# Gate rows of an mLSTM kernel in four parts, and the first two groups' query-key products ahead of their log-weights

## The diff under test

The four gate parts have 128, 128, 256 and 256 columns. A part takes 7 VectorE steps instead of 9: decay and source rows stand in one tile `g_ab`, so that one ScalarE copy makes the rounded part of both, and i - m is formed by GpSimd. The loads of the gates are cut in three, chunk 0 first; the roles are loaded first on ScalarE's queue and two of the loads there move to SyncE's. VectorE makes the first R and L patterns; GpSimd takes the clearing of `kq` 0 and VectorE that of `kq` 1. The warm-up has 4 matmuls instead of 7. `products` stands before `log_weights` for groups 0 and 1. For batch 1, three ScalarE copies of 768 columns become one.

```diff
-WARM_UP = 7
+WARM_UP = 4
-GATE_PARTS = [(0, 2 * CH), (2 * CH, 4 * CH), (4 * CH, S)]
-PART_OF = [0, 0, 1, 1, 2, 2]
+GATE_PARTS = [(0, CH), (CH, 2 * CH), (2 * CH, 4 * CH), (4 * CH, S)]
+PART_OF = [0, 1, 2, 2, 3, 3]
+HI_ROWS = 64 + GR
-GATE_AT = {1: (0,), 2: (1, 2), 3: (3, 4, 5), 4: (6,), 5: (7, 8)}
+GATE_AT = {1: (0, 1, 2, 3, 4, 5, 6), 2: (7,), 3: (8, 9, 10), 4: (11,), 5: (12, 13)}
...
+            load_gates(0)
             load_qk(0)
+            load_gates(1)
             load_kv(0)
+            load_qk(1)
+            load_gates(2)
+            sp.dma_start(sel_raw[:, :, :].rearrange("p g m -> p (g m)"), a["sel"]).then_inc(ld_sel, 16)
             load_o(0)
-            load_qk(1)
             load_kv(1)
...
             for n in range(2):
+                products(n)
                 log_weights(n)
-                products(n)
...
             def gates_hi(part):
+
                 cols = slice(*GATE_PARTS[part])
-                if part == 0:
-                    act.wait_ge(ab_zero, 2)
                 act.wait_ge(gate_step, gates_at(part, 4))
-                act.activation(AB[0][0:H, cols], g_A[0:H, cols], ACT.Copy).then_inc(ah_done, 1)
-
-            def sources_hi(part):
-                cols = slice(*GATE_PARTS[part])
-                act.wait_ge(gate_step, gates_at(part, 7))
-                act.activation(AB[0][64:64 + H, cols], f32(g_bh[0:H, cols]), ACT.Copy).then_inc(ab_hi, 1)
+                act.activation(AB[0][0:HI_ROWS, cols], g_ab[0:HI_ROWS, cols], ACT.Copy).then_inc(ab_hi, 1)
...
                 if n == 0:
+                    gates_hi(1)
                     select()
-                if n == 0:
+                if n == 1:
+                    spread(1)
                     gate(0)
-                if n == 1:
-                    gates_hi(1)
                 if n == 2:
-                    sources_hi(1)
+                    gates_hi(2)
                 if n == 5:
-                    gates_hi(2)
-                if n == 6:
-                    sources_hi(2)
+                    gates_hi(3)
                 if n == 7:
-                    act.activation(g_ah[32:32 + H, :], g_A[32:32 + H, :], ACT.Copy).then_inc(ah_done, 1)
-                    act.activation(AB[1][0:H, :], g_A[32:32 + H, :], ACT.Copy).then_inc(ab_hi, 1)
-                    act.activation(AB[1][64:64 + H, :], f32(g_bh[32:32 + H, :]), ACT.Copy).then_inc(ab_hi, 1)
+                    act.activation(AB[1][0:HI_ROWS, :], g_ab[0:HI_ROWS, :], ACT.Copy).then_inc(ab_hi, 1)
...
-            dve.memset(kq[:, 0].rearrange("p r a t -> p (r a t)"), 0.0).then_inc(clear[0], 1)
+            dve.memset(kq[:, 1].rearrange("p r a t -> p (r a t)"), 0.0).then_inc(clear[1], 1)
             dve.memset(eps[:, :], 1e-6)
-            dve.wait_ge(ld_gates, 16)
+            dve.wait_ge(ld_roles, 16)
+            dve.tensor_copy(R[:, 0], roles[:, 0:4].unsqueeze(2).to_broadcast([P, 4, CH])).then_inc(rl_ready[0], 1)
+            dve.tensor_copy(L[:, 0], roles[:, 4:6].unsqueeze(2).to_broadcast([P, 2, CH])).then_inc(rl_ready[0], 1)
...
+                    dve.wait_ge(im_done, part + 1)
+                    dve.tensor_tensor(g_ab[64:HI_ROWS, cols], g_im[:, cols], g_ab[0:GR, cols],
+                                      ALU.subtract).then_inc(gate_step, 1)
                 elif step == 5:
-                    ready(5)
-                    dve.tensor_tensor(g_i[:, cols], g_i[:, cols], g_A[:, cols], ALU.subtract).then_inc(gate_step, 1)
+                    ready(4)
+                    dve.wait_ge(ab_hi, part + 1)
+                    dve.tensor_tensor(AB[0][32:32 + H, cols], g_ab[0:H, cols], f32(AB[0][0:H, cols]),
+                                      ALU.subtract).then_inc(gate_step, 1)
                 elif step == 6:
-                    ready(6)
-                    dve.tensor_copy(g_bh[:, cols], g_i[:, cols]).then_inc(gate_step, 1)
-                elif step == 7:
...
+                    dve.tensor_tensor(AB[0][96:96 + H, cols], g_ab[64:64 + H, cols], f32(AB[0][64:64 + H, cols]),
                                       ALU.subtract).then_inc(gate_step, 1)
...
             spread_rows(0)
-            spread_rows(1)
+            for step in range(3):
+                gate_rows(1, step)
...
-            dve.wait_ge(ld_gates2, 16)
-            for step in range(4):
-                gate_rows(1, step)
             for n in range(NG // 2):
                 scores(n)
                 if n == 0:
-                    for step in range(4, 9):
+                    for step in range(3, 7):
                         gate_rows(1, step)
+                    spread_rows(1)
                 rest(n)
                 for step in GATE_AT.get(n, ()):
-                    gate_rows(2, step)
+                    gate_row(step)
...
+            pool.memset(kq[:, 0].rearrange("p r a t -> p (r a t)"), 0.0).then_inc(clear[0], 1)
             pool.memset(g_reset[:, :], 1.0).then_inc(reset_ready, 1)
...
+            def gate_sources(part):
+                cols = slice(*GATE_PARTS[part])
+                pool.wait_ge(gate_step, gates_at(part, 0))
+                pool.tensor_tensor(g_im[:, cols], g_i[:, cols], g_m[:, cols], ALU.subtract).then_inc(im_done, 1)
```

More of the change, by code:

```diff
@@ L246, in build @@
     sem = nc.alloc_semaphore
-    ld_gates, ld_gates2, ld_const, ld_sel = sem("ld_gates"), sem("ld_gates2"), sem("ld_const"), sem("ld_sel")
+    ld_gates, ld_const, ld_sel = [sem(f"ld_gates{n}") for n in range(3)], sem("ld_const"), sem("ld_sel")
+    ld_roles = sem("ld_roles")
     ld_o = [sem("ld_o0"), sem("ld_o1")]
@@ L264, in build @@
     Upart_done = sem("Upart_done")
[L265 to L268, removed]
+    gate_step, reset_ready, ea_ready, ab_hi, im_done = (
+        sem("gate_step"), sem("reset_ready"), sem("ea_ready"), sem("ab_hi"), sem("im_done"))
+    const_ready, mask_done, zero_ready, ab_zero = (
+        sem("const_ready"), sem("mask_done"), sem("zero_ready"), sem("ab_zero"))
+    rl_ready = [sem("rl_ready0"), sem("rl_ready1")]
     clear = [sem("clear0"), sem("clear1")]
@@ L292, in build @@
     ln_step, std_done, un_done = sem("ln_step"), sem("std_done"), sem("un_done")
-    GATES = 10 + 9 * 2 + 2
+    GATES = 7 * len(GATE_PARTS)
     def gates_at(part, n):
-        return n + 1 if part == 0 else 10 + 9 * (part - 1) + n
+        return 7 * part + n + 1
     def p_bank(n):
@@ L388, in _, with load_gates @@
         def _(sp):
[L389 to L390 removed]
+            def load_gates(n):
+                cols = (slice(0, CH), slice(CH, 2 * CH), slice(2 * CH, S))[n]
+                sp.dma_start(g_fi[:, :, cols], a["fi"][:, :, cols]).then_inc(ld_gates[n], 16)
             def load_qk(cc):
@@ L476, in _ @@
             load_o(1)
+            sp.dma_start(turned_rows[:, :], a["turned"]).then_inc(ld_rows, 16)
             load_piece(sp, 0)
@@ L1121, in gate_rows @@
                 if step == 0:
+                    if part < 3:
+                        dve.wait_ge(ld_gates[part], 16)
                     dve.tensor_tensor_scan(g_m[:, cols], g_f[:, cols], g_i[:, cols],
@@ L1124, in gate_rows @@
                                            ALU.add, ALU.max).then_inc(gate_step, 1)
-                    if part == 0:
[L1126 to L1137, removed]
+                elif step == 1:
+                    ready(0)
+                    dve.tensor_tensor(g_x[:, lag], g_f[:, lag], g_m[:, prev], ALU.add).then_inc(gate_step, 1)
+                elif step == 2:
+                    ready(1)
+                    dve.tensor_tensor(g_x[:, lag], g_x[:, lag], g_m[:, lag], ALU.subtract).then_inc(gate_step, 1)
+                elif step == 3:
+                    ready(2)
+                    if part == 0:
+                        dve.wait_ge(reset_ready, 3)
+                        dve.wait_ge(ab_zero, 1)
+                    dve.tensor_tensor_scan(g_ab[0:GR, cols], g_reset[:, cols], g_x[:, cols], 0.0, ALU.mult,
@@ L1158, in _, with gate_row @@
-            for step in range(9):
+                    dve.tensor_tensor(AB[0][96:96 + H, cols], g_ab[64:64 + H, cols], f32(AB[0][64:64 + H, cols]),
+                                      ALU.subtract).then_inc(gate_step, 1)
+            def gate_row(n):
+                gate_rows(2 + n // 7, n % 7)
+            for step in range(7):
                 gate_rows(0, step)
@@ L1503, in _ @@
         def _(pool):
+            pool.memset(kq[:, 0].rearrange("p r a t -> p (r a t)"), 0.0).then_inc(clear[0], 1)
             pool.memset(g_reset[:, :], 1.0).then_inc(reset_ready, 1)
-            for b in range(B):
-                pool.memset(f32(AB[b][:, :]), 0.0).then_inc(ab_zero, 1)
-                if b == 0:
-                    pool.wait_ge(reset_ready, 1)
-                    pool.memset(g_reset[:, :].rearrange("p (c t) -> p c t", t=CH)[:, :, 0:1],
-                                0.0).then_inc(reset_ready, 1)
-            pool.memset(kq[:, 1].rearrange("p r a t -> p (r a t)"), 0.0).then_inc(clear[1], 1)
+            pool.wait_ge(reset_ready, 1)
```

(12 more changed lines are left out.)

55 lines of the change are left out of this document (20 added, 35 removed).

## The program it belongs to

```python
def _attn_ref(q, k, v, i_gate, f_gate, o_gate):        # B, H, S, D = 2, 8, 768, 40
    for t in range(S):
        m_new = np.maximum(f_gate[:, :, t] + m, i_gate[:, :, t])
        f_stab = np.exp(f_gate[:, :, t] + m - m_new)
        i_stab = np.exp(i_gate[:, :, t] - m_new)
        m = m_new
        C = f_stab * C + i_stab * outer(v_t, k_t)
        n = f_stab * n + i_stab * k_t
        y[:, :, t] = sigmoid(o_t) * (C @ q_t) / max(|n . q_t|, 1)

def reference(...):
    x = _attn_ref(...)        # (2, 768, 320)
    x = _moe_ref(x, ...)      # token mixing MLP and channel MLP 320 -> 1536 -> 320
    return _moe2_ref(x, ...)  # 2-D Fourier mixing, layer norm, channel MLP 320 -> 1280 -> 320
```

## Baseline

| | |
|---|---|
| time, median of 3 | 369.14 us (369.01 to 369.37) |
| profiled execution, its own time | 368.92 us |
| its span | 367.0 us |
| PE busy | 358.5 us (98%) |
| DVE, ACT, POOL busy | 194.4, 152.4, 129.2 us |
| chain that ended last, by engine | PE 90%, DVE 4%, ACT 3%, issue 2%, DMA 1% |
| DMA moved | 34.36 MB |

### One profiled run, no edit

The page is one execution under the profiler, slowest core; times in us unless marked ns, Lnnn a source line. Parts: engine busy times, 40 slices in busy tenths (PEclk is TensorE's granted clock), DMA queues, the critical chain, the costliest instruction groups (busy, mean ns, idle before and its releaser), DMA issues.

```text
span 367.0 us, 6131 instructions
## 1 busy us (share of the span) xinstructions
PE 358.5 (98%) x2339; PEld 347.4 (95%) x2339; DVE 194.4 (53%) x423; ACT 152.4 (42%) x323; POOL 129.2 (35%) x128
## 2 busy tenths in 40 slices
PE   8899999999999999999999999999999999999996
PEld 3788898999999999999999999999999999999996
DVE  7878764555343352144951686447934784431321
ACT  4678798889573232011341244505305302320310
POOL 6248878988988000010035300734414100000000
PEclk9999999999999999999999999999999999999999
DMA  7968999862434000003032100614051101001001
GB/s 155 249 178 227 239 297 280 208 192 55 147 99 138 20 0 0 20 28 121 1 109 71 56 0 8 226 54 162 2 161 38 36 2 54 0 20 36 1 18 38
DMA packets 18753, 34.36 MB, mean 94 GB/s; under 512 B 2637, under 2 KB 7893, under 8 KB 18725
## 3 DMA queue, kind: packets, MB, share of 16 engines
q1 hardware_dynamic: 17652, 32.40, 31.4%
q0 software_dynamic: 352, 1.31, 1.3%
q10 hardware_dynamic: 720, 0.27, 0.3%
HBM read 29.35 MB, written 4.62 MB: 93 GB/s over the span
## 4 chain that ended last, share of the span: by engine, by line
PE 90%; DVE 4%; ACT 3%; issue 2%; DMA 1%; ACTq 0%; DVEq 0%
PE ps L722 32%; PE ps L699 25%; PE ps L582 5%; PE ps L702 4%; PE ps L701 4%; PE ps L658 3%; PE ps L831 3%; PE ps L636 3%; PE ps L558 2%; PE ps L675 2%; PE ps L567 2%; PE ps L592 2%; PE ps L807 1%; PE ps L538 1%; PE ps L555 1%
## 5 line engine op out<-in xcount | busy, mean ns | idle before, releaser
L1015 ACT ACTIVATE h_hi<-ps 128x384 fp32r<-128x384 f32 x88 | 43.2, 491 | 117.9 <-PE ps L702 117.8
L1262 DVE SCALAR_TENSOR_TENSOR h_lo<-ps,h_hi 128x384 fp32r<-128x384 f32 x88 | 48.8, 555 | 54.5 <-ACT h_hi L1015 54.1
L1268 DVE TENSOR_TENSOR xt<-ps,xt 128x320 f32<-128x320 f32 x24 | 11.8, 490 | 65.6 <-PE ps L722 65.6
L722 PE MATMUL ps<-ch_hi,h_hi 128*128 128x320 f32 x144 | 45.1, 313 | 0.0
L722 PE MATMUL ps<-ch_hi,h_lo 128*128 128x320 f32 x144 | 44.5, 309 | 0.0
L722 PE MATMUL ps<-ch_lo,h_hi 128*128 128x320 f32 x144 | 44.5, 309 | 0.0
L722 PE MATMUL ps<-m_hi,h_hi 128*128 128x320 f32 x120 | 37.3, 311 | 0.0
L722 PE MATMUL ps<-m_hi,h_lo 128*128 128x320 f32 x120 | 37.1, 309 | 0.0
L722 PE MATMUL ps<-m_lo,h_hi 128*128 128x320 f32 x120 | 37.1, 309 | 0.0
L699 PE MATMUL ps<-uT_hi,ch_hi 128*128 128x384 f32 x96 | 32.5, 338 | 0.3 <-DVE xt L1444 0.3
L699 PE MATMUL ps<-uT_lo,ch_hi 128*128 128x384 f32 x96 | 32.1, 335 | 0.0
(11 more groups left out here) (165 smaller groups left out, 867.8 us busy)
## 6 DMA issues: line engine op xcount, KB each, us to landing
ch_raw<-in_ch SPq DMA_DIRECT2D x11, 384.0 KB, 6.2
vk<-in_vk SPq DMA_DIRECT2D x12, 328.0 KB, 4.9
raw<-in_kq SPq DMA_DIRECT2D x16, 240.0 KB, 3.6
m_raw<-in_m SPq DMA_DIRECT2D x11, 320.0 KB, 4.5
kq<-in_kq SPq DMA_DIRECT2D x16, 192.0 KB, 5.5
og<-in_o SPq DMA_DIRECT2D x12, 160.0 KB, 5.2
x_scratch<-xt SPq DMA_DIRECT2D x12, 160.0 KB, 2.2
out<-xt SPq DMA_DIRECT2D x12, 160.0 KB, 1.8
```

The lines of the kernel that those rows point to most:

```text
L722: mm = pe.matmul(bank, h[hx][:, f, i * P:(i + 1) * P], w[wx][:, f], start=(f == 0 and hx == 0 and wx == 0), stop=(f == FCH[k] - 1 and hx = ...
L1015: act.activation(h[0][:, f], h_bank(k, f), ACT.Relu).then_inc(hhi_done, 1)
L1262: dve.scalar_tensor_tensor(out=h[1][:, f], in0=h_bank(k, f), scalar=0.0, in1=f32(h[0][:, f]), op0=ALU.max, op1=ALU.subtract).then_inc(hlo_ ...
L1268: dve.tensor_tensor(xt[:, tile], o_bank(n), xt[:, tile], ALU.add).then_inc(o_done, 1)
```

## Measured

Run time went up by 1.3%.

The changed kernel takes 374.62 us (median of 6 runs, 372.40 to 375.62) against 369.26 us for the kernel before in the same comparison (369.01 to 369.97). The ratio is 1.0132, with a 95% interval of 1.0099 to 1.0164: 5 us slower, where 1.2 us faster was forecast. The six runs differ much more among themselves than those of before, and they do so with their mean granted TensorE clock: 0.995 in the fastest (372.40 us), 0.991 in the next (373.12 us), 0.986 in the other four (374.43 to 375.62 us). The profiled execution took 375.27 us with a span of 373.5 us; TensorE is busy for 361.6 us, 3.1 more than before.

A forecast was written before the change was run, and what follows sets the result against it. The first 14 us were taken as bound by latency of VectorE's gate chain through to the value product, then TensorE almost without idle time. Terms -0.7 - 0.2 - 0.3 = -1.2 us gave 367.9 us, range 366.6 to 369.5.

The forecast's parts named there:

- The start: Shorter first gate part: first L x R product about 1.6 us earlier, first value product nearly 3 us earlier.
- The step that failed: Seven 256-column steps between S of groups 1 and 2 take 3.4 us; 0.7 us gain left at group 3.
- The ScalarE term: Later, two ScalarE copies of 0.84 us go: at most 0.2 us gained there, about as much in neighbouring stretches.
- The rival that was named: Shorter warm-up, more waiting: TensorE's clock falls, some 3 us of work doubles, about 371 us; slower by over 0.2%: 0.18.

## Review

### Why the prediction was wrong

The changed kernel takes 374.62 us where the kernel before takes 369.26; forecast were 367.9 us and a range of 366.6 to 369.5. The main cause: in the queues of ScalarE and VectorE, which they work through in order, the change puts operations that wait ahead of ones that TensorE needs. TensorE stands idle for them at 12, 20 and 31 us (up to 60 us it waits 6.4 us in all, before 2.9), and behind the idle stretches at 12 and 31 us its granted clock falls (0.58 at 14 to 18 us, 0.57 at 36 to 42 us; the lower of its two levels is 1.2 GHz, the upper 2.4). The largest share hangs on one ScalarE copy at 31 us: with that copy alone moved the kernel took 370.94 us. How much is the clock's was measured by useless matmuls in all three stretches, with no order changed: 371.37 us. Each kernel set against the kernel before of its own comparison, the loss went from 5.4 to 2.7 us. So about half of it is the clock's, and half, 2.7 us, the waits'. Filling the stretch at 31 us alone gave nearly as much (371.84 us).

**The start was right in outcome.** The prediction held that making the first part of the gate rows 128 instead of 256 columns long would bring the first value product nearly 3 us earlier. It came at 10.76 instead of 13.39 us. The first L x R product was to come 1.6 us earlier and came 0.7 us earlier (8.86 instead of 9.59): the chain lasted the foreseen 3.0 us but began 0.5 us later, since VectorE's new copy of the roles into R took 1.45 us. The value product gained far more, because S of group 0 was held back by gate rows before and no longer is.

**The step that failed is the one from there to group 3.** The prediction had seven steps of the 256-column part between S of groups 1 and 2 cost 3.4 us, and 0.7 us of gain left at group 3. In the trace these steps begin at 13.54 and end at 19.75 us: 6.2 us. The sum of durations left out the round trip to ScalarE (0.8 us from the end of the source step to the next step, in which the copy also waited for an exponential in front of it), and two of the steps took 1.25 and 1.28 us instead of 0.42 beside GpSimd operations. Log-weights of group 2 came 0.8 us earlier (13.51 instead of 14.28) where 1.3 was forecast, and S of group 3 came at 24.01 instead of 22.43 us, 1.6 us later instead of 0.7 earlier. Nor is this only a matter of order. In a kernel with the orders mended (above all ScalarE's late copy moved, the exponentials of groups 1 and 3 ahead of what stood before them, three of the seven steps put behind S of group 2), S of group 3 still comes at 22.95 us. Before, the rows of chunks 2 and 3 were begun at 10.16 us and R of chunk 2 at 16.63; in the changed kernel they begin at 13.54, because chunk 1's own rows come first, and R of chunk 2 starts at 19.78 us (19.31 with the orders mended). The 2.6 us at the start were borrowed from chunk 2.

**The ScalarE term had the wrong sign.** The prediction counted two copies of 0.84 us less and at most 0.5 us of gain from them. What it didn't look at was where the copies now stand. The one for the last part waits for a VectorE step that comes after group 4; the copy of before at that place waited for an earlier one. ScalarE stood for 3.77 us, and with it the exponential of group 6 and the mask copy behind it; TensorE idled for 2.4 us, and its clock was at the lower level from about 34 to 41 us. Moving that one copy behind the exponential of the next group took the time from 374.62 to 370.94 us, the loss from 5.4 to 2.3 us (each against the kernel before of its comparison): more than half of it hangs on one place in one queue.

**The rival that was named came true by another way.** The prediction gave 371 us for the case that a shorter warm-up and more waiting bring the lower clock. Waiting brought it, the warm-up did not: with 7 warm-up matmuls in the changed kernel the time was 376.11 us, and with 4 in the kernel before 368.61 against 368.68. And it came twice, not once: the granted clock was 0.58 at 14 to 18 us and 0.57 at 36 to 42 us. The early fall is the one nearest to what the prediction feared, and it seems to cost nothing: in two kernels with the same code up to 24 us the log-weights of group 4 began at 20.97 us with it and at 20.94 without, because TensorE had to wait for ScalarE there in either case. The one that costs is the late one, which the prediction did not foresee. It priced the lower clock at some 3 us, and the clock's part was measured at about that (2.7 to 3.25 us), but at another place and by another cause, so the agreement is luck. A query-key product of four matmuls took 1.91 us at the lower level and 1.02 at the upper. The Trainium skill, page "TensorE: Matmul & The Clock Gate", section "What's actually happening", says that the lower clock is the default and that activity lifts it; that no fall is left in four of six runs (mean clock 0.999 or 1.00) when the three idle stretches are filled agrees with it.

**Products ahead of log-weights: no gain seen.** With the old order put back in the kernel with the orders mended, the first value product came 0.55 us later (11.21 instead of 10.66 us), and the time was 369.48 against 369.68 us.

**What stays open.** With the orders mended the kernel takes 369.68 us, 0.22% more than before (interval 0.11 to 0.33%), and with the idle stretch at 12 us filled as well 369.48 (0.05 to 0.27%). No version of the changed kernel beat the kernel before. Part of the rest is the clock (with the stretch filled, the runs in which it held took 368.69 to 369.33 us); whether a better placing of the last part's steps would win the remainder was not settled, since both placings tried ran into the VectorE stall told below. The new order of the loads, i - m on GpSimd and the single copy for batch 1 were not tried by themselves.

### What to carry to other kernels

When work is cut finer to start sooner, follow the second and third chunk through each in-order queue and not only the first: list for each engine what stands in front of the operation that the bottleneck engine needs next, and on what that waits. A sum of durations is a lower bound for a block that hands over to another engine and back. Price an idle stretch of TensorE twice, once as a wait and once as work at the lower clock behind it; useless matmuls in the gap tell the two apart without touching any order, if every gap is filled: with one filled, the clock can fall behind the next.

### What the runs showed of the hardware

A VectorE operation that began while GpSimd worked through operations without a pause could be held for most of that run: 0.68 us became 3.72 and 3.79 us for a two-operand multiplication, which ended within the fifth GpSimd operation, and four one-operand operations together took 5.45 us and a scan 6.32 us, which ended about with the run or 0.5 us behind it. A wait that kept GpSimd idle until the VectorE operation was done brought it back to 0.68 us, and the kernel from 372.00 to 370.32 us. In the kernel before the same multiplication never took over 1.15 us, so a shift of a few tenths of a microsecond decides whether it is met.

The clock fell behind an idle stretch of 1.7 us in a sparse surrounding (0.49 us busy of 12 to 14 us) and of 2.4 us, but not behind one of 2.2 us right after four warm-up matmuls in the kernel before. The length alone does not decide: behind a wait of 1.3 us at 13 us, in two kernels with the same code up to there, it was 0.58 in one profiled execution and 1.00 in the other. Runs of one kernel differ in it: the kernel with the source step after group 3 took 370.35 to 371.03 us in the five runs with a mean clock of 0.995 and 372.97 to 374.02 us in the five others. A kernel near this edge has a wide spread: 372.40 to 375.62 us for the changed one, 369.01 to 369.97 us for the one before.
